# Attention's background transfers in pieces of 256 to 512 KB, one or two a head

### What is the reference?

```python
# attention: q, k, v are (4, 8, 576, 64)
scores = scale * np.matmul(q, k.transpose(0, 1, 3, 2))
thresh = np.max(scores, axis=-1, keepdims=True) - tau
scores = np.where(scores >= thresh, scores, -1e9)
attn = softmax(scores); x = attn @ v          # -> (2304, 512)
# experts: expert_emb (8, 512), w1 (8, 512, 1024), w2 (8, 1024, 512)
logits = normed(x) @ normed(expert_emb).T / tau
expert_idx = np.argmax(logits, axis=1)
for e in range(8):
    mask = expert_idx == e
    out[mask] = gate_w[mask, None] * (np.maximum(x[mask] @ w1[e], 0.0) @ w2[e])
# last layer: w_in (512, 2048), w_out (2048, 512)
h = out @ w_in
g = np.maximum(h, 0.0) + np.log1p(np.exp(-np.abs(h)))
return g @ w_out
```

### Which lines change?

The two loads of 2 MB in step 4 become eight of 512 KB in steps 1 to 8; the two copies in step 7 become eight of 512 KB in steps 6 to 13; the splits move from steps 9 to 12 and 16 to 19 to steps 11 to 18; the load of w1[1] in step 20 becomes four in steps 20 to 23; the 1792 KB of zeros in step 2 become seven writes of 256 KB in steps 9 to 15. Semaphore counts follow.

```diff
+    PART = QUARTER // 4
+    LOADS = {1 + j: divmod(j, 4) for j in range(8)}
+    CASTS = {6 + j: divmod(j, 4) for j in range(8)}
+    SPLITS = {11 + j: divmod(j, 4) for j in range(8)}
+    NEXT = {20 + j: j for j in range(4)}
...
                     load_v(sp, v1[i % 2], i, s_vin[i % 2])
-                if i == 4:
-                    sp.dma_start(first[0][:, :].rearrange("p (kc f) -> p kc f", f=F1),
-                                 w1[0].rearrange("(kc p) f -> p kc f", p=P)).then_inc(s_e0, 16)
-                    sp.dma_start(first[1][:, :].rearrange("p (kc d) -> p kc d", d=DM),
-                                 w2[0].rearrange("(kc p) d -> p kc d", p=P)).then_inc(s_e0, 16)
-
-                if i == 2:
+                if i in LOADS:
+                    u, c = LOADS[i]
+                    w = slice(c * PART, (c + 1) * PART)
+                    src = (w1[0].rearrange("(kc p) f -> p kc f", p=P)[:, c:c + 1, :] if u == 0 else
+                           w2[0].rearrange("(kc p) d -> p kc d", p=P)[:, 2 * c:2 * c + 2, :])
+                    sp.dma_start(first[u][:, w].rearrange("p (kc f) -> p kc f", f=F1 if u == 0 else DM),
+                                 src).then_inc(s_e0[u], 16)
+
+                if 9 <= i < 9 + E - 1:
+                    at = E * CAP + (i - 9) * P
                     sp.wait_ge(s_con, CONSTS)
-                    sp.dma_start(xs_dram[E * CAP:E * CAP + (E - 1) * P, :].rearrange("(p s) (h d) -> p (s h) d", p=P, h=2),
-                                 zeros[:, :].unsqueeze(1).to_broadcast([P, 2 * (E - 1), DM // 2])).then_inc(s_zero, 16)
+                    sp.dma_start(xs_dram[at:at + P, :].rearrange("p (h d) -> p h d", h=2),
+                                 zeros[:, :].unsqueeze(1).to_broadcast([P, 2, DM // 2])).then_inc(s_zero, 16)
...
-            SPLITS = {9: (0, 0), 10: (0, 1), 11: (0, 2), 12: (0, 3), 16: (1, 0), 17: (1, 1), 18: (1, 2), 19: (1, 3)}
-
             def split_first(i):
-                if i == 7:
-                    pool.wait_ge(s_e0, 32)
-                    for u in range(2):
-                        pool.dma_start(unit(2 * u), first[u][:, :]).then_inc(rt.s_cast[u], 16)
-                if i == 20:
-                    pool.dma_start(raw[0][:, :].rearrange("p (kc f) -> p kc f", f=F1),
-                                   w1[1].rearrange("(kc p) f -> p kc f", p=P)).then_inc(rt.s_raw[0], 16)
+                if i in CASTS:
+                    u, c = CASTS[i]
+                    w = slice(c * PART, (c + 1) * PART)
+                    pool.wait_ge(s_e0[u], 64)
+                    pool.dma_start(unit(2 * u)[:, w], first[u][:, w]).then_inc(rt.s_cast[u], 16)
+                if i in NEXT:
+                    c = NEXT[i]
+                    pool.dma_start(raw[0][:, c * F1:(c + 1) * F1],
+                                   w1[1].rearrange("(kc p) f -> p kc f", p=P)[:, c, :]).then_inc(rt.s_raw[0], 16)
                 if i in SPLITS:
                     u, c = SPLITS[i]
-                    pool.wait_ge(rt.s_cast[u], 16)
-                    part = QUARTER // 4
-                    w = slice(c * part, (c + 1) * part)
+                    pool.wait_ge(rt.s_cast[u], 64)
+                    w = slice(c * PART, (c + 1) * PART)
```

More of the change, by code:

```diff
@@ L224, in attention @@
     s_dr = sem("s_dr")
-    s_e0 = sem("s_e0")
+    s_e0 = [sem(f"s_e0{i}") for i in range(2)]
     s_tail = sem("s_tail")
@@ L308, in _ @@
                              zeros[:, :].unsqueeze(1).to_broadcast([P, 2, DM // 2])).then_inc(s_zero, 16)
-            sp.wait_ge(s_zero, 16 * (E + 1))
+            sp.wait_ge(s_zero, 16 * (2 * E - 1))
         @block.tensor
@@ L982, in split @@
             def split(u, n, side):
-                pool.wait_ge(s_cast[u], 16 * (n + 1))
+                pool.wait_ge(s_cast[u], 16 * (n + 4))
                 part = QUARTER // 4
@@ L997, in cast @@
             def cast(u, n, side):
-                pool.wait_ge(s_raw[u], 16 * n)
+                pool.wait_ge(s_raw[u], 16 * (n + (0 if u else 3)))
                 tick()
@@ L1039, in _ @@
             for g in range(2):
-                pool.wait_ge(s_raw[g], 16 * (E + 1))
+                pool.wait_ge(s_raw[g], 16 * (E + (1 if g else 4)))
         @block.tensor
```

### What did one profiled run look like?

The page is one execution under the profiler, slowest core; times in us unless marked ns, Lnnn a source line. Parts: engine busy times, 40 slices in busy tenths (PEclk is TensorE's granted clock), DMA queues, the critical chain, the costliest instruction groups (busy, mean ns, idle before and its releaser), DMA issues. The chain is left out here.

```text
span 1169.3 us, 18078 instructions
## 1 busy us (share of the span) xinstructions
PE 1087.2 (93%) x5747; PEld 851.8 (73%) x5748; DVE 633.0 (54%) x1222; ACT 557.6 (48%) x997; POOL 521.7 (45%) x496
## 2 busy tenths in 40 slices
PE   4988899889999589999999999799999999999997
PEld 4756667666666378888888887578788788788896
DVE  5876878887887222122122121665555556565654
ACT  4765678677787222122122121644444445444444
POOL 7555566676463252764467544233223222213121
PEclk9998989999999789999999999899999999999999
DMA  3465223234221476787866785100010000000000
GB/s 107 140 210 183 74 75 104 61 104 143 62 69 34 133 283 200 239 289 262 288 237 246 279 295 171 46 10 28 1 45 19 10 36 27 9 36 19 1 37 19
DMA packets 59936, 135.32 MB, mean 116 GB/s; under 512 B 24280, under 2 KB 28120, under 8 KB 57056
## 3 DMA queue, kind: packets, MB, share of 16 engines
q0 software_dynamic: 14496, 84.94, 21.0%
q1 hardware_dynamic: 45376, 49.58, 14.0%
HBM read 76.83 MB, written 19.92 MB: 83 GB/s over the span
## 5 line engine op out<-in xcount | busy, mean ns | idle before, releaser
L1368 POOL TENSOR_TENSOR gl<-rc,gh 128x512 fp32r<-128x512 f32 (+1 forms) x80 | 92.9, 1182 | 300.4 <-ACT gh L1496 300.4
L988 POOL TENSOR_TENSOR ring<-raw,ring 128x1024 f32 (+1 forms) x64 | 151.0, 2391 | 47.4 <-DMA ring<-raw 47.2
L564 DVE TENSOR_REDUCE nmx<-sc_ps 128x1 f32<-128x576 f32 x160 | 120.1, 751 | 51.6 <-PE sc_ps L328 50.5
L452 ACT ACTIVATE ering<-sc_ps,nmx 128x576 f32<-128x576 f32 x160 | 118.0, 738 | 34.1 <-DVE nmx L564 33.8
L327 PE MATMUL sc_ps<-khl,qhh 128*128 128x288 f32 x320 | 109.1, 355 | 24.1 <-POOL khl L775 12.1
L1546 DVE TENSOR_SCALAR rc<-c_h 128x512 f32<-128x512 f32 (+1 forms) x80 | 51.0, 638 | 136.8 <-ACT ea L1483 135.1
L1399 PE MATMUL c_h<-c_xT,ring 128*128 128x512 f32 (+2 forms) x320 | 120.5, 377 | 3.0 <-DVE c_xT L1520 3.0
L377 PE MATMUL o_ps<-pT,v 128*64 128x320 f32 (+1 forms) x640 | 111.2, 462 | 10.3 <-DMA v<-in_v_dram 8.6
L1400 PE MATMUL c_h<-c_xT,ring 128*128 128x512 f32 (+2 forms) x320 | 120.5, 376 | 0.0
L1401 PE MATMUL c_h<-c_xT,ring 128*128 128x512 f32 (+2 forms) x320 | 119.5, 373 | 0.0
L463 ACT ACTIVATE pT<-t_ps 128x512 f32<-128x512 f32 (+1 forms) x160 | 90.2, 564 | 60.8 <-PE t_ps L345 59.0
(11 more groups left out here) (201 smaller groups left out, 2350.3 us busy)
## 6 DMA issues: line engine op xcount, KB each, us to landing
ring<-raw POOLq DMA_DIRECT2D x16, 2048.0 KB, 10.6
raw<-in_moe_w_dram POOLq DMA_DIRECT2D x14, 2048.0 KB, 9.6
q_in<-in_q_dram SPq DMA_DIRECT2D x64, 144.0 KB, 2.7
k_in<-in_k_dram SPq DMA_DIRECT2D x64, 144.0 KB, 2.8
xs<-rows_in SPq DMA_DIRECT2D x25, 256.0 KB, 3.7
slots_out<-ys SPq DMA_DIRECT2D x25, 256.0 KB, 3.9
v<-in_v_dram SPq DMA_DIRECT2D x32, 128.0 KB, 2.6
first<-in_moe_w_dram SPq DMA_DIRECT2D x2, 2048.0 KB, 10.8
```

The costliest lines, as they stand in the source:

```text
L452: nc.scalar.activation(flat(ering[g % 2]), halves(sc_ps[g % NS]), ACT.Exp, bias=nmx[:, g % 4:g % 4 + 1]).then_inc(s_e, 1)
L564: nc.vector.reduce_max(nmx[:, at:at + 1], halves(sc_ps[g % NS]), AX_XY, negate=True).then_inc(s_max, 1)
L988: ins = nc.gpsimd.tensor_tensor(ring[:, bass.ds(side, 1), 2 * u + 1, w].rearrange("p o w -> p (o w)"), raw[u][:, w], ring[:, bass.ds(side, ...
```

### How long did it take before?

| | |
|---|---|
| time, median of 3 | 1171.43 us (1169.01 to 1173.76) |
| profiled execution | 1170.88 us, span 1169.3 us |
| busy in the span | PE 1087.2, PEld 851.8, DVE 633.0, ACT 557.6, POOL 521.7 us |
| last V product of attention starts | 380 us |
| V load to landing, min / median / max | 2.1 / 2.6 / 8.9 us |

### Faster or slower?

Run time went down by 1.1%.

The changed kernel takes 1159.25 us (median of 4, 1158.60 to 1159.52); the kernel before, timed beside it, 1172.43 us (1169.01 to 1173.76). The ratio is 0.9885, 95% interval 0.9868 to 0.9903: 1.0% to 1.3% faster. The profiled execution took 1159.52 us, span 1157.9 us, against 1170.88 and 1169.3.

What follows compares the result with a forecast made beforehand. Attention was taken as paced by a TensorE-VectorE loop, about 11.3 us a head, broken by late V transfers. 1171.4 - 13.5 (stalls) + 1.5 (price) = 1159.4 us; 8 times in 10 between 1153 and 1166.

Steps and rivals of the forecast that it cites:

- VectorE's missing busy time in three stretches: In attention, busy time short of 10.5 us per normal stretch, at 84, 108 and 264 us, counted as 13.5 us lost.
- the waits for V alone: TensorE's waits for late V transfers in attention: 8.6 us, in four places, on the path.
- The price set against the gain: Nine more copies and loads issued by GpSimd, and 17 heads sharing queues a little: 1 to 2 us for both.
- A piece was put at 1.5 us of delay ahead of V: In attention, pieces of 256 to 512 KB put about 1.5 us ahead of a V load with several us of room.
- The two loads did not take 10.8 us each: The forecast said the two 2 MB loads take 10.8 us each to land, issued just ahead of a head's small loads.
- 17 heads and some twenty pieces: Forecast counts in attention: 17 heads share queues a little; some twenty pieces might each add 0.7 us of wait.
- The strongest way to no gain: Pieces delay V or K, 14 us in all, giving about 1172 us or more; within 0.5% had 0.11, slower 0.03.

### Why was the prediction right?

The forecast was 1159 us from 1171.4; measured were 1159.25 us, ratio 0.9885.

**The main cause.** V of a head was issued just before it was needed, and a burst of 2 to 4 MB of background traffic held it up; TensorE stood for it, and the whole loop with it. What shows it is the kernel before with all its large transfers whole and V alone issued earlier (one more V buffer, and V ahead of Q and K): 1157.95 us beside 1173.48, ratio 0.9873 (0.9845 to 0.9902), as fast as the change itself. The DMA engines were as full (330 GB/s in 72 to 84 us, 347 in the kernel before) and V landed as much as 16.8 us after its issue, yet TensorE never waited for it. VectorE's holes were gone: 9.97 of 12 us busy in 84 to 96 us (4.06 in the kernel before) and 10.58 in 108 to 120, with the copies running (5.88). So the large transfers cost nothing that shows by themselves; the pieces helped because the little room that V had is then nearly enough.

**How much room.** SyncE's timeline of the kernel before, at the head that stalled, and that V's landing (min, median, max of its two parts):

```profile
68.09 0.59 SPq L291 DMA_DIRECT2D first<-in_moe_w_dram  x1
68.72 0.51 SPq L293 DMA_DIRECT2D first<-in_moe_w_dram  x1
...
76.36 0.59 SPq L260 DMA_DIRECT2D v<-in_v_dram  x1
76.99 0.53 SPq L262 DMA_DIRECT2D v<-in_v_dram  x1
...
DMA to landing us min/median/max: 8.6/8.7/8.9
```

and the same of the changed kernel:

```profile
77.25 0.59 SPq L266 DMA_DIRECT2D v<-in_v_dram  x1
77.87 0.53 SPq L268 DMA_DIRECT2D v<-in_v_dram  x1
...
78.45 0.59 SPq L301 DMA_DIRECT2D first<-in_moe_w_dram  x1
...
DMA to landing us min/median/max: 2.3/2.4/2.6
```

The product would have started at 82.1 us (86.09 less the wait of 4.00), so V had 5.7 us from its issue. Undisturbed it lands in 2.6 us; behind the 4 MB it took 8.9. In the kernel, SyncE waits for a K buffer to come free before it gets to V, and V's issue at 76.36 follows K's at 75.21; that is why it was so late.

At the copies the kernel before shows how much the order counts. V's 128 KB were issued at 103.70 us, just ahead of the first copy (103.95), and landed in 2.7 us. V's last 16 KB were issued at 104.32, behind that copy, and took 7.2. The loads of V with their KB and us to landing, and the product that waited:

```profile
v<-in_v_dram SPq DMA_DIRECT2D x2, 128.0 KB, 2.7
...
v<-in_v_dram SPq DMA_DIRECT2D x2, 16.0 KB, 7.2
...
111.74 1.59 PE L377 MATMUL o_ps<-pT,v 128*64 128x320 f32 x8 [2.88 <-DMA v<-in_v_dram]
```

**The terms of the sum.** The step that took VectorE's missing busy time in three stretches for lost time (6.4, 4.6 and 2.5 us) holds: by heads the change gave back 6.3, 4.0 and 2.6 us, 12.9 for the 13.5 of the forecast. That step was better than the waits for V alone, which add to 8.6 us. The rest at the loads came with the clock: with TensorE stalled, the granted clock in 84 to 96 us was 0.72, between its two levels of 1.2 and 2.4 GHz, and score matmuls took 0.44 us instead of 0.29; in the changed kernel it was 1.00 there. With the loads alone whole again, it fell to 0.72 in that stretch again, and the kernel took 1166.80 us. A fall of the clock does not need such a stall, though: with V ahead of Q and K, the kernel before had 0.72 in 312 to 324 us too, with no wait for V there. The price set against the gain (1.5 us for more issues and shared queues) came out small, as forecast, but no run measures it. The changed kernel has 1.5 us of waits for V left, and attention became 12.3 us shorter where the three places gave back 12.9. The nine more issues made GpSimd 5.2 us busier, which did not show.

**What was off.** A piece was put at 1.5 us of delay ahead of V. For the pieces of the loads nothing stands ahead of V: SyncE issues each just behind it, they land in 4.1 us (median) and the next V comes some 9 us later; V at 77.25 us landed in 2.6 us, as undisturbed. GpSimd's pieces (copies, next load) do meet V, which landed up to 5.0 us after its issue behind one of them. With room between 3.7 and 5.7 us that fitted narrowly, and in three places not quite. One of the three, 0.5 us at 181 us with 3.7 us of room, is not the pieces' work: with the zeros written whole and later, no piece was near, and 0.4 us of it stayed. The two loads did not take 10.8 us each, which is their median: they landed 8.0 and 13.6 us after their issue. The forecast also counted 17 heads and some twenty pieces; the change touches 19 and makes 27 pieces. And the parts do not add to the whole when one of them is undone: loads whole, copies whole, and next load with zeros whole move the last head by 6.3, 1.5 and 1.6 us, 9.4 of 12.3. The copies' undoing had to come at step 10 instead of 7, where head 11 took 3.4 us longer, of which 1.5 us were left at the last head. Why heads 12 and 13 took 2.1 us back was not tried. The whole time of that run (ratio 0.9884) shows no loss at all, so that the pieces of the copies are needed once the loads are in pieces is not shown.

**The other side.** The strongest way to no gain, that some twenty pieces each delay V or K by 0.7 us, 14 us in all (19 us with all 27), was there in kind and about a tenth of that in size: three waits for V, 1.5 us together, 0.6 the longest.

**The queues.** In the kernel before with only V ahead of Q and K, the copies were issued by GpSimd and V by SyncE, on another queue, 0.5 us behind the first copy and 0.3 us ahead of the second. V landed up to 16.7 us after its issue, at 115.5 us; TensorE waited 2.71 us for it. The Trainium skill, DMA: Bandwidth & Descriptors, section "Issuing engines are not separate DMA queues", says that DMAs of all issuing engines run on the same 16 DMA engines and interleave; the trace agrees in that V's queue of its own did not keep it clear of the copies. The same page of the Trainium skill, section "Queues, rings and completion order", says that each DMA engine takes turns between queues, packet by packet, which would let 144 KB of V through long before 4 MB of copies; with 16.7 us, later than the second copy's landing at 114.8 us, the measurement goes against that, at least for when V's completion is signalled. No run here tells late data from a late signal.

### What carries over to other kernels?

Before cutting a background transfer, look at how long the small load that ends the wait is issued before its use, and compare that with its landing inside the burst. Here a room of 5.7 us or less stood against landings of 8.9 us (loads) and 7.2 us (copies); either side can be moved, by pieces or by an earlier issue with one more buffer, for about the same 1.2%. Where the issuing engine waits for another buffer ahead of a load, that load is issued later than its own buffer asks for. And look at what is issued ahead: 128 KB of V took 2.7 us when issued just ahead of the first copy of 2 MB, and 16.3 us when issued 0.5 us behind it and ahead of the second. In that case even 14.6 us of room did not do.

### What did the runs show of the hardware?

A small load issued on one queue, between two copies of 2 MB within the on-chip memory on another queue, landed about when the second copy did: V 16.1 to 16.8 us after its issue in two runs, in one of them at 114.7 and 115.5 us, with the copies at 107.1 and 114.8. In the kernel before, the 128 KB issued 0.25 us ahead of the first copy landed in 2.7 us. And while the bursts ran, issuing itself was slow: SyncE's issue of one V load took 3.40 us at 68.47 us, against 0.37 to 0.59 us otherwise. Full DMA engines did not slow the compute engines: with a share of 1.02 to 1.06, VectorE kept its 10.58 of 12 us and TensorE 11.63 to 11.65.
